# A fused delta-rule attention and two expert layers on one core: the gated layer's second products divided six and two, and one stored sum moved a unit later

**Trace summary.** The page is one execution under the profiler, slowest core; times in us unless marked ns, Lnnn a source line. Parts: engine busy times, 40 slices in busy tenths (PEclk is TensorE's granted clock), DMA queues, the critical chain, the costliest instruction groups (busy, mean ns, idle before and its releaser), DMA issues.

```text
span 1619.9 us, 38148 instructions
## 1 busy us (share of the span) xinstructions
PE 1561.1 (96%) x15622; PEld 1387.5 (86%) x15622; DVE 951.4 (59%) x1685; ACT 637.4 (39%) x1233; POOL 574.1 (35%) x790
## 2 busy tenths in 40 slices
PE   6899999999989999999999999999999998999999
PEld 5788888888878989999999999999878887888888
DVE  5777888788633445555555555555555564555545
ACT  3343444444312333233332343233445544455452
POOL 4654544445305610003200131002455554544540
PEclk8899999999999999999999999999999999999999
DMA  6335443453348555033231141342432163323111
GB/s 144 69 84 143 115 102 94 113 119 80 86 152 299 185 169 175 8 110 95 101 118 53 66 137 51 96 141 90 156 118 89 52 191 118 98 86 133 55 34 39
DMA packets 212684, 176.69 MB, mean 109 GB/s; under 512 B 87040, under 2 KB 168320, under 8 KB 212512
## 3 DMA queue, kind: packets, MB, share of 16 engines
q1 hardware_dynamic: 210848, 173.47, 35.7%
q10 hardware_dynamic: 1664, 0.79, 0.2%
HBM read 134.90 MB, written 39.32 MB: 108 GB/s over the span
## 4 chain that ended last, share of the span: by engine, by line
PE 63%; DVE 3%; ACT 2%; POOL 1%; DMA 1%; issue 1%; SPq 0%; DVEq 0%; ACTq 0%; POOLq 0%
PE bank L1864 21%; PE bank L1866 21%; PE bank L1865 21%; DVE tb L1792 1%; DVE hpool L1785 1%; ACT hpool L1557 1%; DMA yc_lo<-room 1%; ACT bank L1557 1%; PE bank L1931 0%; POOL room L1540 0%; DMA xpool<-x_lo 0%; ACT wch L1557 0%; POOL wcl L1523 0%; POOL w2sl L1530 0%; POOL stage L1538 0%
## 5 line engine op out<-in xcount | busy, mean ns | idle before, releaser
L1864 PE MATMUL bank<-w2sl,hpool 128*128 128x384 f32 x864 | 290.9, 337 | 7.2 <-DVE hpool L1785 7.2
L1865 PE MATMUL bank<-w2sh,hpool 128*128 128x384 f32 x864 | 292.6, 339 | 0.0
L1866 PE MATMUL bank<-w2sh,hpool 128*128 128x384 f32 x864 | 292.0, 338 | 0.0
L1704 DVE SCALAR_TENSOR_TENSOR acc<-bank,pn,acc 128x384 f32<-128x384 f32 x312 | 188.8, 611 | 91.3 <-PE bank L1866 91.3
L1557 ACT ACTIVATE bank<-bank 128x512 f32<-128x512 f32 x216 | 125.7, 582 | 222.9 <-PE bank L1866 222.9
L1781 DVE SCALAR_TENSOR_TENSOR hpool<-bank,hpool 128x512 fp32r<-128x512 f32 x144 | 99.4, 692 | 145.0 <-ACT hpool L1638 145.0
L1864 PEld LDWEIGHTS bank<-w2sl,hpool 128*128 128x128 f32 x864 | 162.8, 188 | 25.4 <-DVE hpool L1785 8.4
L1865 PEld LDWEIGHTS bank<-w2sh,hpool 128*128 128x128 f32 x864 | 162.7, 188 | 18.0
L1638 ACT ACTIVATE hpool<-bank 128x512 fp32r<-128x512 f32 x144 | 86.0, 599 | 226.8 <-PE bank L1866 226.3
L1864 PE MATMUL bank<-xpool,wch 128*128 128x512 f32 x408 | 161.6, 396 | 5.4 <-ACT bank L1557 4.2
L1866 PEld LDWEIGHTS bank<-w2sh,hpool 128*128 128x128 f32 x864 | 162.7, 188 | 0.0
(11 more groups left out here) (204 smaller groups left out, 3380.3 us busy)
## 6 DMA issues: line engine op xcount, KB each, us to landing
w1raw<-in_moe_w_gate SPq DMA_DIRECT2D x18, 384.0 KB, 3.3
w1raw<-in_moe_w_val SPq DMA_DIRECT2D x18, 384.0 KB, 3.3
w1raw<-in_moe_w_out SPq DMA_DIRECT2D x18, 384.0 KB, 4.1
yc_hi<-stage SPq DMA_DIRECT2D x27, 256.0 KB, 4.0
brep<-in_beta SPq DMA_DIRECT2D x24, 256.0 KB, 5.7
xpool<-x_hi SPq DMA_DIRECT2D x22, 256.0 KB, 3.4
xpool<-x_lo SPq DMA_DIRECT2D x22, 256.0 KB, 4.1
k_raw<-in_k SPq DMA_DIRECT2D x12, 384.0 KB, 4.7
```

What stands on the lines that cost most here:

```text
L1704: return nc.vector.scalar_tensor_tensor(out=rows, in0=src[:, 0:D], scalar=pn[:, tile, e:e + 1], in1=rows, op0=ALU.mult, op1=ALU.add)
L1864: mm(dst, stat[0], mov[1], start=first, stop=False, skip_group_check=True)
L1865: mm(dst, stat[1], mov[0], start=False, stop=False, skip_group_check=True)
L1866: return mm(dst, stat[0], mov[0], start=False, stop=last, skip_group_check=True)
```

**Timings so far.**

| what | value |
|---|---|
| median of 3 runs | 1618.57 us (1617.37 to 1619.64) |
| the profiled execution's own time | 1621.73 us |
| its span | 1619.9 us |
| PE busy | 1561.1 us (96%) |
| DVE busy | 951.4 us (59%) |
| ACT busy | 637.4 us (39%) |
| POOL busy | 574.1 us (35%) |
| chain of waits, PE's share of the span | 63% |
| mean granted TensorE clock | 0.983 |

**Task.**

```python
for t in range(S):                       # attention: B=4, H=8, S=768, D=48
    y[t]  = q[t] @ state
    state = state + beta[t] * outer(k_n[t], v[t] - state.T @ k_n[t])
x = y as rows of (B*S, H*D) = (3072, 384)
# layer 1: 4 experts, all of them on every token, F = 1024
out = sum_e p[:, e:e+1] * (relu(x @ w1[e]) @ w2[e])
# layer 2: gated, d_ff = 1536
gate = sigmoid(out @ w_gate);  val = out @ w_val
return (gate * val) @ w_out
```

**Modification.** It does four things. (1) In the gated layer a gate's unit takes six pieces of the second product (places 0, 2, 3, 4, 6, 7) and a value's unit two (places 0, 4). (2) The high and low part of the value's fourth product are made in the gate's unit that follows, behind the seed copy and the P5 copy on ScalarE and behind the first total on VectorE. (3) The sum T2 is split by GpSimd, and stored, one unit later than T3. (4) At the end of the attention the four stores of the low part of x are issued by SyncE and no longer by ScalarE, and the load of the first x for layer 1 waits until the last window's x has landed.

```diff
--- before.py
+++ after.py
@@ -391,11 +391,10 @@
 
                 def store_y(w, o):
                     sp.wait_ge(yh_done, 2 * w + o + 1)
-                    if w < NW - 1:
-                        sp.wait_ge(yl_done, 2 * w + o + 1)
+                    sp.wait_ge(yl_done, 2 * w + o + 1)
                     for c in range(2):
                         tok = first_token(w, c)
-                        for src, dst in ((yhi[o], x_hi), (ylo[o], x_lo))[:1 if w == NW - 1 else 2]:
+                        for src, dst in ((yhi[o], x_hi), (ylo[o], x_lo)):
                             rows = dst.rearrange("(j two d) n -> two d j n", two=2, d=D)[o]
                             sp.dma_start(rows[:, :, tok:tok + P],
                                          src[DP * c:DP * c + D, :, :].bitcast(F32)).then_inc(y_out[o], 16)
@@ -464,6 +463,7 @@
                 store_y(NW - 1, 1)
                 load_x(NW - 1)
                 sp.wait_ge(u2_rdy, 2 * NW)
+                sp.wait_ge(x_in, 64 * (NW + 1))
                 for dst, src in zip(x_first, (x_hi, x_lo)):
                     sp.dma_start(dst.bitcast(F32), src.rearrange("(t p) n -> p t n", p=P)[:, :, 0:T])\
                         .then_inc(x_first_in, 16)
@@ -619,14 +619,6 @@
                         act.wait_ge(yt_rdy, 2 * w + o + 1)
                         past(act, y_out[o], 64 * w)
                         copy(yhi[o][:, :, :], wide(rbank[o])).then_inc(yh_done, 1)
-                    if step == "y" and w == NW - 1 and o == 1:
-                        for n in range(2):
-                            act.wait_ge(yl_done, 2 * w + n + 1)
-                            for c in range(2):
-                                tok = first_token(w, c)
-                                rows = x_lo.rearrange("(j two d) n -> two d j n", two=2, d=D)[n]
-                                act.dma_start(rows[:, :, tok:tok + P],
-                                              ylo[n][DP * c:DP * c + D, :, :].bitcast(F32)).then_inc(y_out[n], 16)
 
                 def pre(step, w, p, which):
                     if step == "square":
@@ -1236,12 +1228,14 @@
 
             g = group_of(u) - 1
             kind = kind_of(u)
-            return [(g, k) for k in (range(8) if kind is None else range(4 * kind, 4 * kind + 4))] if g >= 0 else []
+            return [(g, k) for k in (range(8), range(6), range(6, 8))[0 if kind is None else kind + 1]] if g >= 0 else []
+
+        PLACE = ({0: 0, 2: 1, 3: 2, 4: 3, 6: 4, 7: 5}, {0: 6, 4: 7})
 
         NUMBER, count = {}, 0
         for u in range(NU + 1):
             some = pieces_of(u) if u < NU else [(NALL - 1, k) for k in range(8)]
-            cut = 6 if kind_of(u) is None else 3
+            cut = 6 if kind_of(u) is None else 4
             for piece in some[:cut]:
                 NUMBER[piece] = count
                 count += 1
@@ -1258,7 +1252,7 @@
             if q < 0:
                 return -1
             i = BLOCK.index(n) if n in BLOCK else [i for i, t in TOTAL.items() if n in t][0]
-            return FIRST_TURN[q][i]
+            return FIRST_TURN[q][i] + (n == T2)
 
         def loaded(at):
             return max(last_unit((at - NSLOT) // 9), made(at))
@@ -1384,11 +1378,14 @@
                         for part in range(2):
                             sp.dma_start(yc[part][s, :, BLOCK[i], :].bitcast(F32), direct_parts[part].bitcast(F32))\
                                 .then_inc(direct_out, 16)
-                    for n in TOTAL.get(i, ()):
-                        sp.wait_ge(t2_split, 2 * (4 * s + SPLIT[n]))
-                        for part in range(2):
-                            sp.dma_start(yc[part][s, :, n, :].bitcast(F32), total_parts[part].bitcast(F32))\
-                                .then_inc(total_out, 16)
+                    for n in TOTAL.get(i, ())[:1]:
+                        store_total2(s, n)
+
+                def store_total2(s, n):
+                    sp.wait_ge(t2_split, 2 * (4 * s + SPLIT[n]))
+                    for part in range(2):
+                        sp.dma_start(yc[part][s, :, n, :].bitcast(F32), total_parts[part].bitcast(F32))\
+                            .then_inc(total_out, 16)
 
                 def store_out(g):
                     s = (g - NG) // NQ
@@ -1420,6 +1417,8 @@
                         load_gated(v // 2 + 1, v % 2)
                     if u >= NG and kind_of(u) == 0 and (u - NG) // 2 + 1 < NS * NQ:
                         load_gated((u - NG) // 2 + 1, 2)
+                    if u - 1 in TURN and TURN[u - 1][1] == 2:
+                        store_total2(TURN[u - 1][0], T2)
                     if u in TURN:
                         store_made(u)
                     while at < end and loaded(at) <= u:
@@ -1547,8 +1546,10 @@
                         low_gated(v)
                     if kind_of(u) == 0:
                         low_out((u - NG) // 2)
+                    if u - 1 in TURN and TURN[u - 1][1] == 2:
+                        split_total(TURN[u - 1][0], T2)
                     if u in TURN:
-                        for n in TOTAL.get(TURN[u][1], ()):
+                        for n in TOTAL.get(TURN[u][1], ())[:1]:
                             split_total(TURN[u][0], n)
 
             @block.scalar
@@ -1652,6 +1653,8 @@
                         act.wait_ge(p5_rdy, u + 1)
                         act.wait_ge(d_summed, u)
                         copy(p5, BE[:, :]).then_inc(p5_copied, 1)
+                    if u > NG and kind == 0:
+                        last_high(g - 1)
                     act.wait_ge(u2_rdy, u + 1)
                     released(u - 1, 2)
                     copy(BC[:, :], BA[:, :]).then_inc(c_seeded, 1)
@@ -1684,12 +1687,18 @@
                         act.wait_ge(q_rdy, NUMBER["turn", u] + 1)
                         past(act, direct_out, 32 * (n - 1))
                         copy(direct_parts[0], obank[NUMBER["turn", u] % 3][:, :]).then_inc(turned, 1)
-                    out(3, BD, c22_rdy)
+                    if kind != 1:
+                        out(3, BD, c22_rdy)
+
+                def last_high(g):
+                    act.wait_ge(prod_done, 4 * (g - NG) + 4)
+                    copy(hpool[:, g % 2, 3, 0, :], prod).then_inc(qh_done, 1)
 
                 for c in range(NCK):
                     chunk(c)
                 for u in range(NU):
                     unit(u)
+                last_high(NALL - 1)
 
             @block.vector
             def _(dve):
@@ -1826,32 +1835,39 @@
                         last(7)
                     elif kind == 0:
                         total(g - 1, 0)
+                        if u > NG:
+                            last_low(g - 1)
                         add_a()
                         total(g - 1, 1)
                         add_d()
                         total(g - 1, 2)
+                        total(g - 1, 3)
                         turn(u)
-                        total(g - 1, 3)
+                        total(g - 1, 4)
+                        total(g - 1, 5)
                     else:
-                        total(g - 1, 4)
+                        total(g - 1, 6)
                         add_a()
                         product(0, BB, c11_rdy)
-                        total(g - 1, 5)
                         low(0, BB)
                         add_d()
                         product(1, BA, c12_rdy)
-                        total(g - 1, 6)
+                        total(g - 1, 7)
                         low(1, BA)
                         product(2, BC, c21_rdy)
                         low(2, BC)
                         product(3, BD, c22_rdy)
-                        total(g - 1, 7)
-                        low(3, BD)
+
+                def last_low(g):
+                    dve.wait_ge(qh_done, 4 * g + 4)
+                    nc.vector.tensor_tensor(hpool[:, g % 2, 3, 1, :], prod, hpool[:, g % 2, 3, 0, :].bitcast(F32),
+                                            ALU.subtract).then_inc(ql_done, 1)
 
                 for c in range(NCK):
                     chunk(c)
                 for u in range(NU):
                     unit(u)
+                last_low(NALL - 1)
                 for k in range(8):
                     total(NALL - 1, k)
 
@@ -1959,8 +1975,8 @@
                             down(NCK - 1, k)
                         elif u and kind is None:
                             piece(g - 1, k)
-                        elif u and k % 2 == 0:
-                            piece(g - 1, 4 * kind + k // 2)
+                        elif u and k in PLACE[kind]:
+                            piece(g - 1, PLACE[kind][k])
 
                     released(u - 1, 1)
                     if kind is not None:
```

**Effect.** New time over old: 0.9907, so faster.

| | before | after |
|---|---|---|
| median | 1619.11 us (4 runs, 1617.37 to 1621.24) | 1604.22 us (4 runs, 1601.69 to 1606.16) |
| ratio | | 0.9907, 95% interval 0.9887 to 0.9926 |
| profiled execution's own time, span | 1621.73 us, 1619.9 us | 1601.69 us, 1599.9 us |
| mean granted clock | 0.983 | 0.990 |

The change is worth 14.9 us, 0.9%. The two traces differ by more than the medians, 20.0 us. Three parts of the span can be told apart in every trace: up to the last window's second copy into `yhi`, from there to TensorE's first matmul of layer 1's chunks, and from there to the end.

A forecast was written before the change was run, and what follows sets the result against it. The prediction took TensorE to bound the kernel, busy 24.58 of an ordinary 25 us in the gated layer. Its terms, -10.5 - 7.1 + 15.5 + 1 = -1.1 us, gave 1617.5 us, range 1608 to 1626.

The forecast's parts named there:

- the new wait: Gated layer: TensorE waits for the third product's low part, about 0.9 us per group, 17 times, 15.5 us added.
- the first term: Gated layer, two stretches where GpSimd waits for T3's store: T2 a unit later brings back 4.1 and 6.4 us, together 10.5 us.
- The removed seed wait: Gated layer: TensorE's wait for the seed copy behind the value's fourth product goes, 17 times 0.42 us, 7.1 us saved.
- The failed step: Value's unit: third low part ends 2.55 us behind its product, three block products cover 2.1 us, wait about 0.9 us.
- VectorE's 0.3 us of delay: Value's unit: pieces missing earlier bring VectorE about 0.3 us late to the third product, behind the second's low part.
- way to the other side: Gated layer: the new wait lowers the clock each group, or is 1.3 us and not 0.9; then 1625 us or more.
- The order of transfers behind the attention: Behind the attention: the changed order of stores and loads was put at nothing, within 1.5 us.

**Why the prediction was wrong.**

The forecast was 1617.5 us (1608 to 1626), 1.1 us faster; 1604.2 us was measured, 14.9 us faster and below the range. The miss of 13.8 us is made up of 5.0 us by which the new wait was put too high, 4.7 us by which the removed one was put too low, 3.3 us behind the attention that were put at nothing, and 1.3 us that no part of the change accounts for, less 0.5 us of the first term.

**The main cause of the gain is the sum T2, split and stored one unit later.** With that alone the kernel took 1608.5 us against 1618.3 us, and the trace's part from layer 1's first chunk on 1130.2 us against 1139.1 to 1141.2 us without it: 10.0 us. GpSimd no longer stands 4.1 and 5.9 us for a store that holds its only pair of buffers, so the next weights, ScalarE's copies and the third low part come in time, and TensorE keeps its clock at 2.4 GHz (before: 0.93 and 0.86 granted in the two windows of 25 us). The forecast term, counted in missing matmuls, was 10.5 us. This step was right.

**The removed seed wait was undersized.** TensorE waited once per group for ScalarE's seed copy, which stood behind the value's fourth product. The forecast took 17 times 0.42 us, 7.1 us, the idle time of TensorE in an ordinary window. Moving the fourth product's two parts into the next unit, with the pieces left four and four, brought 11.8 us (1118.4 against 1130.2 us), and a group (a gate's and a value's unit) went from 24.86 to 24.18 us, 0.68 us. The idle time that the profile shows for TensorE starts at the modelled end of a matmul, which lies behind the next one's usual start: 512-column matmuls start 0.23 us apart and are drawn 0.39 us long. About 0.16 us of each wait is hidden there. Another 0.10 us is lost at the first matmul behind this wait, which the next one follows 0.34 and not 0.23 us later. In after too, a wait drawn as 0.45 us goes with a group that is 0.59 us longer. The Trainium skill, Perfetto Trace Analysis, section "Tensor Engine Instruction (MATMUL, LD_WEIGHTS)", says that the end of a TensorE instruction in a profile is an estimate and not an observation; these numbers agree.

**The failed step is the price of the division six and two: the new wait was put at 0.9 us per group.** With no piece in place 6 of the value's unit, TensorE waits for the low part of the third product, a subtraction on VectorE. The forecast was 15.5 us for 17 groups, and 1 us at the end. (Its stated terms, 2.55 us from the third product to the end of its low part and 0.3 us of delay, less 2.1 us of cover, make 0.75 us and not 0.9; and its way to the other side, 1.3 us and not 0.9, makes 1624.3 us, not 1625.) The step from the missing piece to a wait for the third low part was right, and so was VectorE's 0.3 us of delay. The 0.9 us, however, took over the 1.16 us that this low part needed in before, as if it were the operation's own length. It is 0.70 us in after, and the wait 0.45 us: 0.46 us less in each of 16 groups, 7.4 us of drawn wait, of which the hidden 0.16 us of every wait took part back. The 1.16 us was a collision with GpSimd's instructions for the low weights. With only the order of those instructions changed, the same operation took 0.97 us, TensorE waited 0.72 us, and a group took 25.05 us in place of 24.77 us. The trace of before had shown it too: in its last two groups, where GpSimd makes no low weights, this low part took 0.69 us. The Trainium skill, SBUF — State Buffer, section "SBUF: two separate sides", says that a VectorE operation with two SBUF inputs and a GpSimd operation that reads SBUF hold a shared port for a whole instruction, whichever starts first. The trace agrees in kind (in after it is a pair of GpSimd instructions that grows from 1.71 to 2.16 us instead), but the low part ended 0.55 us after the GpSimd instruction that it had met, with 1.16 us as with 0.97 us, and not its own full 0.69 us after it.

In all, six and two cost 11.5 us against four and four (1589.9 us for the whole kernel with four and four and the rest of the change). It paid back almost exactly what the moved fourth product brought, so the gated layer gained little more than T2's 10 us. The forecast had the two at 7.1 and 16.5 us, a net loss of 9.4 us where there was 0.3 us of gain or nothing. That the two nearly cancel is luck, as far as the runs show.

**The order of transfers behind the attention was put at nothing and is worth 3 to 3.5 us.** The stretch from the second copy of the last window to the first chunk went from 27.9 and 28.4 us to 24.9 us. In before, ScalarE issued the loads of the low part of the last x behind the two loads of 768 KB of the first x, and they landed in 5.5 us. With only the wait for them ahead of the first x they landed in 2.4 us and the stretch took 21.3 us. With only the stores moved off ScalarE they landed in 3.1 us, TensorE's 1.9 us wait for the hidden low part was gone too, and the stretch took 23.4 us. Part of this is clock: granted were 0.88 in the stretch in before, 0.93 in after, and 1.00 with either edit alone. The forecast gave no reason for putting this at nothing; what it left out was what stood ahead of a load, and what ScalarE did late. By the whole kernel's time either edit alone looks larger than that (1611.2 against 1618.3 us with the stores, 1606.6 against 1617.8 us in a single run with the wait), because the attention ahead of it was shorter in those traces as well.

Sum by the traces: 10.0 us from T2, 3.3 us behind the attention, 0.3 us from the two moves in the gated layer, 13.6 us of 14.9 us. The remaining 1.3 us can lie in the attention, which the change does not touch and which took 440.9 to 451.2 us in eight traces, at a granted clock of 0.96 in before and 0.97 or 0.98 in all changed kernels; what sets that stays open. The strongest way to the other side, a clock that falls at each new wait, did not occur: it stayed at 1.00 through the groups with waits of 0.45 us, and of 0.72 us too.

**What to carry to other kernels.**

Where a helper engine splits data through one pair of buffers, look at what stands behind its wait for the store; moving one job by one unit was worth 10 us here, counted correctly from the matmuls missing in a window. A duration copied from the trace of before carries that kernel's collisions with it: for an operation that takes 0.68 us in most places and 1.16 us in one, both lengths belong in the sum once its place in time moves. Look whether the same place is shorter where the other engine is idle, as in the last two groups here. And judge the parts of a change apart: here one part gained 11.8 us and another gave 11.5 us back, and the kernel without the latter took 1589.9 us.

**What the runs showed of the hardware.**

- A VectorE subtraction of two 128x512 SBUF tensors took 0.68 to 0.70 us alone. Where it started while a GpSimd subtraction of SBUF tensors ran, it ended 0.55 us after that one: with 0.61, 0.43, 0.23 and 0.15 us of GpSimd's instruction left it took 1.16, 0.97, 0.78 and 0.70 us. Where VectorE had started first, it was GpSimd's instruction that took 0.44 us longer (1.18 and not 0.74 us).
- A wait of TensorE that the profile gives as 0.42 to 0.72 us lengthened the period of the work by 0.59 to 0.87 us.
- The granted clock stayed at 1.00 through 17 groups with such a wait each. Within 1 us of the end of each of the eight waits of 2.7 to 4.1 us in the turns of the gated layer, two in each of the four traces with T2 split beside T3, it fell to 1.2 GHz.
- Loads of 128 KB issued from one engine right behind 1.5 MB that another engine had issued landed in 5.5 us, and in 2.4 us when issued ahead of it.
